# Turning the inner activations of the expert tiles on VectorE and through DRAM

## The edit

Tiles 0 and 1 keep the turn on TensorE. From tile 2 on, VectorE turns `ps_hid` in 32x32 blocks into `hid` (`turn_blocks`). ScalarE's DMA queue stores the whole tile of 128x1024 to the DRAM tensor `h_blocks` (`send_blocks`) and fetches it back with four DMAs, one for each 32 partitions of the destination, which exchange the blocks between groups of partitions (`fetch_blocks`). ScalarE applies the ReLU while it rounds to `hT_hi` (`blocks_hi`), and VectorE takes the rest with one instruction (`blocks_lo`). Within a partition the turned activations lie with the index of the 128-wide chunk innermost, so that `down` reads stationary operands with a stride of 8 elements, for all tiles. `up` runs half by half instead of alternating between the two banks, except in the first tile.

```diff
@@ -45,6 +45,7 @@
 
 MAX_TILES = EARLY_TILES + (N - LEAST_EARLY + NE * (P - 1)) // P
 XG_BUFS = 5
+SQ = 32
 FIRST_LOOPED = EARLY_TILES + 1
 TILE_COLS = 44
 TILE_LOOPS = -(-(MAX_TILES - FIRST_LOOPED) // XG_BUFS)
@@ -194,6 +195,7 @@
         y_slots = nc.dram_tensor("y_slots", [MAX_TILES * P, ROW], F32, kind="Internal").ap()
         y_head = nc.dram_tensor("y_head", [HEAD_TILES * P, ROW], F32, kind="Internal").ap()
         gate_rows = nc.dram_tensor("gate_rows", [N, 1], F32, kind="Internal").ap()
+        h_blocks = nc.dram_tensor("h_blocks", [P, FE], F32, kind="Internal").ap()
         w_comb = nc.dram_tensor("w_comb", [PAIRS_F, P, COMB], F32, kind="Internal").ap()
 
         def keep(name, shape, dt):
@@ -441,6 +443,8 @@
         gT_done, gT_hi, gT_split = sem("gT_done"), sem("gT_hi"), sem("gT_split")
         hid_done, hid_copied = sem("hid_done"), sem("hid_copied")
         hT_done, hT_hi_done, hT_split = sem("hT_done"), sem("hT_hi_done"), sem("hT_split")
+        h_stored, h_in = sem("h_stored"), sem("h_in")
+        half_used = sem("half_used")
         y_done, y_copied, y_stored = sem("y_done"), sem("y_copied"), sem("y_stored")
         gate_ready, gateT_done, gateT_copied, gate_stored = (
             sem("gate_ready"), sem("gateT_done"), sem("gateT_copied"), sem("gate_stored"))
@@ -495,6 +499,14 @@
 
             return ((rank + 1 + other) % 2) * W_SLOT
 
+        flat = lambda t: t[:, :, :].rearrange("p a b -> p (a b)")
+        part_of = lambda t, s: flat(t).rearrange("p (q a) -> p q a", q=P)[:, :, s * FEC // HALVES:(s + 1) * FEC // HALVES]
+        sent = lambda k: k - EARLY_TILES
+
+        def block_chunk(t, f):
+
+            return flat(t).rearrange("p (q a) -> p a q", q=P)[:, f]
+
         block = ctx.enter_context(nc.Block())
 
 
@@ -905,7 +917,7 @@
                 for s in halves:
 
                     act.wait_ge(hT_done, HALVES * k + (s + 1))
-                    copy(hT_hi[:, s * 4:(s + 1) * 4, :], ps_hT[s]).then_inc(hT_hi_done, 1)
+                    copy(part_of(hT_hi, s).rearrange("p q a -> p a q"), ps_hT[s]).then_inc(hT_hi_done, 1)
 
             take_hidden(0, [0])
             x_hi(1)
@@ -920,20 +932,45 @@
             nc.scalar.activation(sig_warm[:, :], c_("identity")[:, 0:1], ACT.Sigmoid)
             x_hi(2)
             store_y(0, True)
+            def send_blocks(i):
+
+                act.wait_ge(hid_copied, HALVES * i + HALVES)
+                act.dma_start(h_blocks, flat(hid)).then_inc(h_stored, DMA_INC)
+
+            def fetch_blocks(i):
+
+                act.wait_ge(h_stored, DMA_INC * sent(i) + DMA_INC)
+                rows = h_blocks.rearrange("(i q) (o x) -> o q i x", q=SQ, o=P // SQ)
+                for o in range(P // SQ):
+                    act.dma_start(flat(hid)[o * SQ:(o + 1) * SQ, :].rearrange("q (i x) -> q i x", i=P // SQ), rows[o]).then_inc(
+                        h_in, DMA_INC)
+
+            def blocks_hi(i, s):
+
+                act.wait_ge(h_in, 4 * DMA_INC * sent(i) + 4 * DMA_INC)
+                if s == 0:
+                    act.wait_ge(half_used, i)
+                else:
+                    act.wait_ge(y_done, i)
+                nc.scalar.activation(part_of(hT_hi, s), part_of(hid, s), ACT.Relu).then_inc(hT_hi_done, 1)
+
+            def expert_step(i, head):
+                store_y(i - 2, head)
+                send_blocks(i)
+                x_hi(i + 1)
+                fetch_blocks(i)
+                for s in range(HALVES):
+                    blocks_hi(i, s)
+
+            send_blocks(2)
             x_hi(3)
-            take_hidden(2)
-            hidden_hi(2)
+            fetch_blocks(2)
             act.wait_ge(steer_ready, 1)
             used_tiles = steering(act, T_TILES, TILES, MAX_TILES)
             last_tile = steering(act, T_LAST, TILES - 1, MAX_TILES - 1)
-
-            def expert_step(i, head):
-                store_y(i - 2, head)
-                take_hidden(i)
-                x_hi(i + 1)
-                hidden_hi(i)
-
             mix_free = steering(act, T_MIXFREE, 1, MAX_TILES)
+            for s in range(HALVES):
+                blocks_hi(2, s)
             with act.Fori(FIRST_LOOPED, HEAD_TILES + 2) as i:
                 expert_step(i, True)
             with act.Fori(HEAD_TILES + 2, READY_TILE) as i:
@@ -952,12 +989,13 @@
             for j in READY_TURNS[0]:
                 take_turned(0, j)
             store_y(READY_TILE - 2)
-            take_hidden(READY_TILE)
+            send_blocks(READY_TILE)
             x_hi(READY_TILE + 1)
+            fetch_blocks(READY_TILE)
             for j in READY_TURNS[1]:
                 take_turned(0, j)
             for s in range(HALVES):
-                hidden_hi(READY_TILE, [s])
+                blocks_hi(READY_TILE, s)
                 for j in READY_TURNS[2 + s]:
                     take_turned(0, j)
             with act.Fori(TILES, MAX_TILES) as i:
@@ -1158,8 +1196,8 @@
             def hidden_lo(k):
                 for s in range(HALVES):
                     dve.wait_ge(hT_hi_done, HALVES * k + (s + 1))
-                    part = slice(s * 4, (s + 1) * 4)
-                    tt(hT_lo[:, part, :], ps_hT[s], hT_hi[:, part, :].bitcast(F32), ALU.subtract).then_inc(hT_split, 1)
+                    hi, lo = [part_of(t, s).rearrange("p q a -> p a q") for t in (hT_hi, hT_lo)]
+                    tt(lo, ps_hT[s], hi.bitcast(F32), ALU.subtract).then_inc(hT_split, 1)
 
             def count_early():
 
@@ -1435,17 +1473,35 @@
                 tt(y_out[:, 0:DM], bank[:, :], gate_slot[:, bass.ds(k % XG_BUFS, 1)].to_broadcast([P, DM]), ALU.mult).then_inc(
                     y_copied, 1)
 
+            def turn_blocks(i):
+
+                for s in range(HALVES):
+                    dve.wait_ge(hid_done, HALVES * i + (s + 1))
+                    dve.wait_ge(hT_split, HALVES * i + (s + 1 - HALVES))
+                    nc.vector.transpose(part_of(hid, s).rearrange("p (o q) a -> p a o q", o=P // SQ),
+                                        ps_hid[s][:, :].rearrange("p (a o q) -> p a o q", o=P // SQ, q=SQ)).then_inc(hid_copied, 1)
+
+            def blocks_lo(i, s):
+
+                dve.wait_ge(hT_hi_done, HALVES * i + (s + 1))
+                nc.vector.scalar_tensor_tensor(part_of(hT_lo, s), part_of(hid, s), 0.0, part_of(hT_hi, s).bitcast(F32),
+                                               ALU.max, ALU.subtract).then_inc(hT_split, 1)
+
             def expert_step(i, head, gates=None):
+                turn_blocks(i)
                 x_lo(i + 1)
-                hidden_lo(i)
+                blocks_lo(i, 0)
                 take_y(i - 1, head, gates=gates)
+                blocks_lo(i, 1)
 
             last_gate = dve.snap((last_tile + (TILE_CYCLE - 1)) % TILE_CYCLE)
             dve.wait_ge(early_gates_in, DMA_INC * EARLY_TILES)
             take_y(0, True, ps_y_of[0])
+            turn_blocks(2)
             x_lo(3)
-            hidden_lo(2)
             take_y(1, True, ps_y_of[1])
+            for s in range(HALVES):
+                blocks_lo(2, s)
             dve.wait_ge(gate_in, DMA_INC * (XG_BUFS - EARLY_TILES))
             with dve.Fori(FIRST_LOOPED, HEAD_TILES + 1) as i:
                 expert_step(i, True)
@@ -1745,16 +1801,17 @@
                 wait(pe, hid_copied, HALVES * k)
                 if not fine:
                     pe.wait_ge(w_ready, EXPERT_PIECES * rank + W_PIECES)
-                for d in range(DC):
-                    if fine:
+                steps = [(d, s) for d in range(DC) for s in range(HALVES)] if fine else [
+                    (d, s) for s in range(HALVES) for d in range(DC)]
+                for d, s in steps:
+                    if fine and s == 0:
                         pe.wait_ge(w_ready, d + 1)
-                    for s in range(HALVES):
-                        col = d * FE + s * BANK
-                        last = split_products(ps_hid[s][:, :], xT_hi[:, d, :], xT_lo[:, d, :],
-                                              W[:, bass.ds(at_slot + (W1_HI + col), BANK)],
-                                              W[:, bass.ds(at_slot + (W1_LO + col), BANK)], d == 0, d == DC - 1)
-                        if d == DC - 1:
-                            last.then_inc(hid_done, 1)
+                    col = d * FE + s * BANK
+                    last = split_products(ps_hid[s][:, :], xT_hi[:, d, :], xT_lo[:, d, :],
+                                          W[:, bass.ds(at_slot + (W1_HI + col), BANK)],
+                                          W[:, bass.ds(at_slot + (W1_LO + col), BANK)], d == 0, d == DC - 1)
+                    if d == DC - 1:
+                        last.then_inc(hid_done, 1)
 
             def down(k, rank, at_slot, half, bank=ps_y, bank_free=True, chunks=range(FEC // HALVES)):
                 pe.wait_ge(hT_split, HALVES * k + (half + 1))
@@ -1764,11 +1821,13 @@
                         pe.wait_ge(y_copied, k)
                 for f in [half * FEC // HALVES + c for c in chunks]:
```

(7 more changed lines are left out.)

## The computation

```python
for e in range(E):
    mask = e_idx == e
    h = np.maximum(x[mask] @ w1[e], 0.0)          # 512 -> 1024
    out[mask] = gate_w[mask, None] * (h @ w2[e])  # 1024 -> 512
# dense block behind it
h = x @ w_in
g = h * (1.0 / (1.0 + np.exp(-1.702 * h)))
return g @ w_out
```

## The kernel as it stood

| what | value |
|---|---|
| time, median of 3 runs | 965.47 us (965.24 to 968.03) |
| span of the profiled execution | 967.7 us |
| TensorE (PE) busy | 948.6 us, 98% |
| VectorE (DVE) busy | 486.0 us, 50% |
| ScalarE (ACT) busy | 410.0 us, 42% |
| mean granted TensorE clock | 0.993 |
| span from 215 to 453 us: PE busy | 238.00 of 238.00 us, clock 1.00, DMA share 0.44 |
| same stretch: DVE, ACT, POOL busy | 56.73, 58.69, 99.51 us |

### Profiler output for the unedited kernel

One profiled execution on the slowest core, in us unless ns is written; L12 is line 12 of the kernel. 1 busy time (PEld: TensorE's weight loads), 2 busy tenths in 40 slices (PEclk: granted clock), 3 DMA queues, 4 the chain that ended last, 5 costly groups with the idle time before them and its releaser, 6 DMA issues.

```text
span 967.7 us, 16741 instructions
## 1 busy us (share of the span) xinstructions
PE 948.6 (98%) x5941; PEld 777.3 (80%) x5942; DVE 486.0 (50%) x759; ACT 410.0 (42%) x657; POOL 247.3 (26%) x279
## 2 busy tenths in 40 slices
PE   7999999999999999999999999999999999999997
PEld 5777877888888888888788888888888888888886
DVE  3487584222222222234756884555687545666453
ACT  2335522222222222233666654356665445565442
POOL 4435416655333765300120001032000200000011
PEclk8999998999999999999999999999999999999999
DMA  7778586656344657211452224464123444223342
GB/s 255 248 284 316 182 187 196 218 196 209 119 131 143 237 196 250 66 46 68 127 188 66 86 89 136 147 211 137 66 88 87 153 141 163 88 87 87 98 134 73
DMA packets 51721, 145.19 MB, mean 150 GB/s; under 512 B 6204, under 2 KB 6372, under 8 KB 47540
## 3 DMA queue, kind: packets, MB, share of 16 engines
q1 hardware_dynamic: 30160, 85.50, 27.5%
q0 software_dynamic: 11504, 40.74, 12.9%
q10 hardware_dynamic: 9972, 17.89, 5.2%
HBM read 100.81 MB, written 34.90 MB: 140 GB/s over the span
## 4 chain that ended last, share of the span: by engine, by line
PE 94%; DMA 2%; issue 1%; DVE 1%; ACT 1%; POOL 0%; SPq 0%; POOLq 0%; ACTq 0%; DVEq 0%
PE bank L1738 26%; PE bank L1740 26%; PE bank L1739 26%; PE bank L1777 2%; PE bank L1648 2%; PE bank L1622 2%; DMA qk_in<-qk 2%; PE bank L1657 1%; PE bank L1600 1%; PE bank L1638 1%; PE bank L1609 1%; PE bank L1857 1%; PE bank L1668 1%; PE bank L1682 1%; PE bank L1689 0%
## 5 line engine op out<-in xcount | busy, mean ns | idle before, releaser
L1740 PE MATMUL bank<-w_hi,act_lo 128*128 128x512 f32 x384 | 150.3, 391 | 0.0
L1738 PE MATMUL bank<-w_hi,act_hi 128*128 128x512 f32 x384 | 150.1, 391 | 0.0
L1739 PE MATMUL bank<-comb_lo,act_hi 128*128 128x512 f32 x384 | 150.0, 391 | 0.0
L1738 PE MATMUL bank<-mix_hi,w_hi 128*128 128x512 f32 x336 | 131.8, 392 | 1.7 <-ACT h_sum L835 0.8
L1740 PE MATMUL bank<-mix_hi,comb_lo 128*128 128x512 f32 x336 | 131.6, 392 | 0.0
L1739 PE MATMUL bank<-mix_lo,w_hi 128*128 128x512 f32 x336 | 131.0, 390 | 0.0
L835 ACT ACTIVATE w_hi<-comb 128x1024 fp32r<-128x1024 f32 x96 | 96.0, 1002 | 76.0 <-PE bank L1740 73.2
L784 POOL DMA_INDIRECT out<-f_out,token_idx x24 | 26.1, 1088 | 385.6 <-ACT f_out L835 303.2
L1162 DVE TENSOR_TENSOR hT_lo<-bank,hT_hi 128x512 fp32r<-128x512 f32 x52 | 35.8, 691 | 119.4 <-ACT hT_hi L835 119.4
L1497 DVE TENSOR_TENSOR comb_lo<-comb,w_hi 128x1024 fp32r<-128x1024 f32 x48 | 58.7, 1224 | 72.6 <-ACT w_hi L835 71.8
L1503 DVE TENSOR_TENSOR h_sum<-bank,h_sum 128x512 f32<-128x512 f32 x72 | 49.5, 689 | 78.9 <-PE bank L1740 78.7
(11 more groups left out here) (238 smaller groups left out, 1641.5 us busy)
## 6 DMA issues: line engine op xcount, KB each, us to landing
comb<-w_comb SPq DMA_DIRECT2D x24, 1024.0 KB, 5.1
comb<-w_out SPq DMA_DIRECT2D x48, 512.0 KB, 3.5
qk_in<-qk SPq DMA_DIRECT2D x24, 512.0 KB, 4.0
raw<-w SPq DMA_DIRECT2D x24, 512.0 KB, 6.3
weights<-raw POOLq DMA_DIRECT2D x16, 512.0 KB, 4.6
w_comb<-mix_in POOLq DMA_DIRECT2D x8, 1024.0 KB, 4.3
y_slots<-y_out ACTq DMA_DIRECT2D x26, 256.5 KB, 4.3
v_in<-v SPq DMA_DIRECT2D x24, 256.0 KB, 5.5
```

Source lines behind the costliest of these rows:

```text
L1738: mm(dst, hi, w_hi, start=first, stop=False, skip_group_check=skip)
L1739: mm(dst, hi, w_lo, start=False, stop=False, skip_group_check=skip)
L1740: return mm(dst, lo, w_hi, start=False, stop=last, skip_group_check=skip)
```

## A guess before measuring

TensorE bounds at 12.32 us a tile before the change; afterwards the 12.8 us ring was to set the period. 965.5 us plus 12 us for 24 tiles plus 5 us at the last tile gave about 982 us, range 950 to 1012.

## On the chip

New time over old: 1.1005, so slower.

The changed kernel takes 1063.8 us (median of 4 runs, 1060.0 to 1065.5) against 965.4 us before: a ratio of 1.1005, 95% interval 1.0967 to 1.1043. It is 98 us slower. The span of the profiled execution is 1063.7 us.

A forecast was written before the change was run, and what follows sets the result against it.

The forecast's parts named there:

- the ring: Turns, store, fetch, rounding, subtractions and y bank in series: 12.8 us a tile, above TensorE's 11.44, about 12 us in 24 tiles.
- the last tile: Last expert tile: a 10.8 us chain behind only one 5.5 us down projection, 5 us more of idle TensorE.
- The store: ScalarE's queue writing 512 KB to DRAM in each looped tile: 4.4 us.
- The fetch: ScalarE's queue reading the 512 KB back in 1 KB pieces: 4.4 us, as one 512 KB transfer.
- The block turn: VectorE's turn of each half-tile: 0.69 us, an estimate taken from its half-tile pass, twice a tile.
- the hand-overs: Passing work between engines and queue along the ring: counted as nothing, set against transfers landing sooner in quiet stretches.
- The subtraction: VectorE's subtraction of each half after ScalarE's rounding: 0.69 us, counted twice in the ring.
- The other side of the prediction: Both transfers land in some 3.2 us, ring 10.4 us, TensorE stays the bound: 948 us; chance of faster 0.25.
- the 11.44 us a tile: TensorE's time for an expert tile without its two turns, down from 12.32 us.
- two turns of 0.44 us: TensorE's half-tile turns, taken out of 24 of 26 tiles: 24 x 0.88 = 21 us given back.

## Review

### Why the prediction was wrong

The prediction said that the kernel gets slower, since a ring in series, two block turns, store, fetch, rounding, subtraction, y bank and second subtraction, would take longer than TensorE needs for a tile. That mechanism is the main cause of the loss. With the store and the fetches left out the kernel took 965.8 us against the changed kernel's 1063.8 us, so the exchange through DRAM costs 98 us, all of the loss. It costs mainly by its latency in series: with as much traffic, but with the fetches not waiting for the store, the kernel took 986.5 us, 77 us less, at a higher DMA share (0.74 against 0.61 from 215 to 453 us).

Wrong was the size, 982 us with a range up to 1012 us. The step that failed is the price of the ring: 12.8 us a tile forecast, 16.19 us measured, which makes 23 x 3.39 = 78 us, and the 82 us that were missing lie almost wholly there. With 5 us more at the last tile the terms come to 83 us; 3 us go off again, since the kernel before takes 12.47 us over the same 23 tiles and not 12.32. The terms:

- **The store** was priced at 4.4 us and took 4.40 us on average. That it agrees so closely is in part luck, as single stores took 2.6 to 8.8 us.
- **The fetch** was priced at 4.4 us by one 512 KB transfer, and its leg took 6.02 us on average. The leg begins at the first of four issues, which one after the other take 1.8 to 3.4 us on ScalarE's queue: the last begins 1.67 us behind the first on average, and ScalarE can start 4.35 us behind that. So the excess, 1.6 us a tile and 38 us in all, the largest single term missed, is as long as the row of issues that the prediction left out. The 1 KB pieces are not the main reason: in pieces of 4 KB the leg was 5.8 us and the kernel took 1056.8 us. Why the legs range from 4.0 to 8.8 us was not isolated.
- **The block turn** was priced at 0.69 us, as another pass over 128x512 values, and took 1.14 us; it comes twice a tile, and the passes made 4.7 us in the median tile instead of 4.0. The two turns alone are 0.9 us over their price, so the hand-overs, counted as nothing, cost nothing on balance, as neighbouring passes overlap a little. The step of 8 elements with which the turn writes may be the reason: ScalarE's rounding and VectorE's subtraction in tiles 0 and 1, which turn nothing, took 1.14 and 1.17 us with that step and 0.60 and 0.69 us without it. The order of VectorE's list puts both turns of the next tile behind this tile's last subtraction.
- **The subtraction** was priced at 0.69 us. Two of 48 took 7.5 and 7.2 us, because GpSimd subtracted weights at that moment. Before the change one operand of this pass lay in PSUM and the other in SBUF; the change made both lie in SBUF. With the second operand read from PSUM again the longest took 0.69 us, and the kernel 1047.3 us, 16.5 us less, of which the two passes explain 13. By "SBUF — State Buffer" of the Trainium skill, section "SBUF: two separate sides", a VectorE operation with two SBUF inputs and a GpSimd operation that reads SBUF contend for one shared pair of ports as for an exclusive lock. The traces agree, with 7.17 us of VectorE beside 6.95 us of GpSimd, and show that VectorE may wait for three of GpSimd's instructions in a row.
- **One tile** met the work of the dense block that ScalarE and VectorE do between: its passes took 17.9 us instead of 4.7, some 13 us that the prediction had not looked for. Not all of it is loss: in the kernel before TensorE's tile there takes 14.9 us instead of 12.3.
- **The last tile** made TensorE idle for 10.5 us, where 5 us were forecast; its fetch leg was 8.7 us.

The other side of the prediction, a gain down to 948 us if the transfers landed soon, could not happen. The step that failed there is the 11.44 us a tile that TensorE would need without its turns. The change stores the turned activations with a step of 8 elements, and loading them as the stationary operand takes 332 ns instead of 188 ns. The load is mostly hidden behind the matmul before it, but the layout alone, in the kernel before, made each tile 0.60 us longer and the kernel 982.3 us, 16.6 us slower. So two turns of 0.44 us were given up for a layout that costs 0.60 us. Transfers did land soon in one turn of the changed kernel, 2.7 us for the store and 4.7 us for the fetch, and it still took 12.03 us, with TensorE busy throughout at a granted clock of 1.00. Without any exchange the period was 11.9 us, and as TensorE also waited on VectorE for 10.4 us, 4.5 of them behind one subtraction that GpSimd held up, the kernel took 965.8 us, no less than before. "SBUF — State Buffer", section "Door 1: The DMA port swizzle", of the Trainium skill says that consecutive accesses to one 16-byte line of SBUF run at full bandwidth and that each access that crosses to a new line pays. A step of 8 float32 values is 32 bytes, so each value lies in a line of its own, and the loads of 332 ns against 188 ns agree with that.

The granted clock fell too, to 0.91 from 215 to 453 us. That followed from the idle time: it was 0.99 with the store out of the chain and 1.00 without the exchange, with the same loads and matmuls. It adds little to the loss, since most turns of the ring have no matmul in their chain of waits: where TensorE was busy throughout, a tile took 12.74 and 12.95 us at 0.89 and 0.87, and 12.03 us at 1.00.

### What to carry to other kernels

An exchange through DRAM is paid twice, store and fetch in series, and then with every pass before its buffer is free again. Sum that whole ring with its issues, by the slower cases of the rows, and compare it with the bounding engine's time for a tile, not with the time saved. Before such an exchange is built, run the kernel with the exchange left out: here that took 965.8 us against 965.4, no gain at all. A new layout is priced where it is read, and a new home of an operand (SBUF instead of PSUM) by what else uses that port.

### What the runs showed of the hardware

- A stationary operand of 128x128 float32r values with a step of 8 elements loads in 332 ns instead of 188 ns; behind a 512-column matmul that cost 0.60 us in 24 matmuls.
- Passes over 128x512 float32 values from PSUM that write SBUF with a step of 8 elements took 1.14 us on ScalarE and 1.17 us on VectorE, instead of 0.60 and 0.69 us. VectorE's 32x32 block transpose, which wrote with the same step, took 1.14 us. With groups of four neighbouring values the rounding and the subtraction took 0.63 and 0.69 us.
- A VectorE pass with both operands in SBUF took up to 10.7 us instead of 0.69 us beside four GpSimd subtractions with SBUF operands (2.4 us each), and it did not get in between them even where GpSimd issued a DMA (0.55 us). With one operand in PSUM it took 0.69 us at the same place.
- From the issue of a 512 KB store to DRAM to the first issue of its fetch took 2.6 to 8.8 us in the same kernel, and from there to the use of the fetched 512 KB 4.0 to 8.8 us.
